# Attention plus two fused MLPs on one core: softmax work of the first two iterations moved between engines and slots

**Trace summary.** How to read it: one execution, slowest core, us unless ns; L and a number is a source line. 1 busy time by engine, 2 the same in 40 slices (tenths; PEclk the granted TensorE clock), 3 DMA queues, 4 the chain that set the end, 5 groups by cost and what they waited for, 6 DMA issues and landing times.

```text
span 1338.9 us, 20349 instructions
## 1 busy us (share of the span) xinstructions
PE 1310.7 (98%) x5792; PEld 1065.6 (80%) x5792; DVE 1057.5 (79%) x1620; ACT 944.5 (71%) x1691; POOL 789.9 (59%) x556
## 2 busy tenths in 40 slices
PE   5989999999999999999999999999999999999998
PEld 4768888888888888888888888888888888888886
DVE  6678878778788787787887878878778788787776
ACT  2567768678677686786776867767768677676666
POOL 2616376574673765746747657467476574674646
PEclk9999999999999999999999999999999999999999
DMA  9002220211202202112022021120220201202000
GB/s 363 17 3 55 61 56 8 63 32 31 63 0 63 55 8 63 29 33 63 0 63 55 8 63 26 36 63 0 63 55 8 63 23 39 52 4 55 2 7 16
DMA packets 26424, 59.11 MB, mean 44 GB/s; under 512 B 6688, under 2 KB 6816, under 8 KB 25760
## 3 DMA queue, kind: packets, MB, share of 16 engines
q1 hardware_dynamic: 26400, 58.81, 15.9%
HBM read 17.89 MB, written 6.29 MB: 18 GB/s over the span
## 4 chain that ended last, share of the span: by engine, by line
PE 95%; DVE 2%; SPq 1%; DMA 1%; ACT 1%; issue 0%; POOL 0%; POOLq 0%; ACTq 0%
PE sums L645 13%; PE sums L641 13%; PE sums L642 13%; PE hidden L641 13%; PE hidden L645 13%; PE hidden L642 13%; PE attn L641 5%; PE attn L645 5%; PE attn L642 5%; SPq L276 1%; DVE probs L522 1%; DMA stages<-kvT 1%; DVE probs L534 0%; DVE neg_max L477 0%; ACT probs L355 0%
## 5 line engine op out<-in xcount | busy, mean ns | idle before, releaser
L335 POOL TENSOR_TENSOR g_lo<-stages,g_hi 128x512 fp32r<-128x512 f32 x384 | 526.2, 1371 | 511.3 <-ACT g_hi L405 509.0
L581 DVE SCALAR_TENSOR_TENSOR g_lo<-hidden,g_hi 128x512 fp32r<-128x512 f32 x384 | 261.6, 681 | 180.4 <-ACT g_hi L419 178.6
L419 ACT ACTIVATE g_hi<-hidden 128x512 fp32r<-128x512 f32 x384 | 230.1, 599 | 234.1 <-PE hidden L645 227.0
L556 DVE SCALAR_TENSOR_TENSOR stages<-stages 128x512 f32<-128x512 f32 x368 | 295.7, 803 | 22.1 <-ACT stages L433 20.5
L573 DVE TENSOR_TENSOR stages<-hidden,stages 128x512 f32<-128x512 f32 x384 | 265.2, 691 | 12.7
L433 ACT ACTIVATE stages<-hidden 128x512 f32<-128x512 f32 x368 | 221.3, 601 | 68.8 <-PE hidden L645 41.0
L405 ACT ACTIVATE g_hi<-stages 128x512 fp32r<-128x512 f32 x384 | 241.8, 630 | 22.6 <-DVE stages L573 22.4
L330 POOL TENSOR_TENSOR pT_lo<-stages,pT_hi 128x512 fp32r<-128x512 f32 x132 | 216.8, 1642 | 0.0
L641 PE MATMUL hidden<-x_hi,w1i_lo 128*128 128x512 f32 x384 | 152.2, 396 | 0.8 <-ACT x_hi L373 0.8
L645 PE MATMUL sums<-g_lo,w2o_hi 128*128 128x512 f32 x384 | 151.9, 395 | 0.8 <-POOL g_lo L335 0.7
L641 PE MATMUL sums<-g_hi,w2o_lo 128*128 128x512 f32 x384 | 151.5, 395 | 1.1 <-ACT stages L413 1.1
(11 more groups left out here) (112 smaller groups left out, 2051.9 us busy)
## 6 DMA issues: line engine op xcount, KB each, us to landing
stages<-stages SPq DMA_DIRECT2D x352, 96.0 KB, 2.1
q_raw<-qT SPq DMA_DIRECT2D x24, 256.0 KB, 2.6
stages<-kvT SPq DMA_DIRECT2D x12, 512.0 KB, 8.8
outT<-stages SPq DMA_DIRECT2D x24, 256.0 KB, 2.0
stages<-w_out SPq DMA_DIRECT2D x2, 1024.0 KB, 14.1
stages<-w_in SPq DMA_DIRECT2D x2, 1024.0 KB, 14.0
stages<-w_inT SPq DMA_DIRECT2D x1, 1024.0 KB, 13.9
probs<-w_sr SPq DMA_DIRECT2D x1, 64.0 KB, 1.8
```

The source lines that it names most:

```text
L335: nc.gpsimd.tensor_tensor(g2_lo[s % RING][:], g2[s % RING], g2_hi[s % RING][:].bitcast(F32), ALU.subtract).then_inc(g2_split, 1)
L419: nc.scalar.activation(g1_hi[s % RING][:], h1[s % HBANKS], ACT.Relu).then_inc(g1_hi_done, 1)
L556: nc.vector.scalar_tensor_tensor(g2[s % RING], g2[s % RING], 1.0, g2[s % RING], ALU.min, ALU.mult).then_inc(bent_done, 1)
L581: nc.vector.scalar_tensor_tensor(g1_lo[s % RING][:], h1[s % HBANKS], 0.0, g1_hi[s % RING][:].bitcast(F32), ALU.max, ALU.subtract).then_inc ...
```

**Starting point.**

| what | value |
|---|---|
| median of 3 runs | 1341.33 us (1340.83 to 1342.65) |
| span of the profiled execution | 1338.9 us |
| TensorE busy | 1310.7 us (98%) |
| VectorE busy | 1057.5 us (79%) |
| ScalarE busy | 944.5 us (71%) |
| GpSimd busy | 789.9 us (59%) |
| share of TensorE in the chain that ended last | 95% |

**Task.**

```python
# q: 12288 x 128, kv: 384 x 32 x 128, all float32
kv_pool = kv.reshape(B, H // 4, 4, W // 4, 4, C).mean(axis=(2, 4))
k = v = kv_pool.reshape(B, -1, C) @ w_sr          # 768 keys
s = (q @ k.T) / sqrt(C)
a = exp(s - s.max(-1)); a /= a.sum(-1) + 1e-9
x = a @ v
h = x @ moe_w_in;  x = maximum(0.01 * h, h) @ moe_w_out          # d_ff = 2048
h = x @ moe2_w_in
g = where(h >= 1, h, where(h <= -1, 0, (h + 1) ** 2 / 4))
out = g @ moe2_w_out                                             # d_ff = 2048
```

**Patch.** Four things are changed, all in the written-out iterations 0 and 1. The normalisation of block 1's last tile goes from VectorE to ScalarE, in slot 6; ScalarE's rounding of block 2's queries goes from slot 6 to slot 7. Of VectorE's transpositions of block 2, tile 1 goes from slot 14 to the end of slot 15 of iteration 0 (behind the low part of block 1's attended values), and tile 2 from slot 0 to slot 1 of iteration 1, so that the row maximum of tile 3 no longer stands behind it. GpSimd's low part of block 3's queries is made ahead of the low part of the second MLP's first slot instead of behind it. In iteration 1 the scores, maxima, exponentials and normalisations of block 3 stand one slot later (a lag of 3 slots instead of 2), and its transpositions too (5 instead of 4).

```diff
-NEXT_BLOCK = {12 + 2 * t: t for t in range(SUB - 2)}
-NEXT_Q_SLOT = 6
-SECOND_SCORE_LAG, SECOND_BLOCK_LAG = 2, 4
+NEXT_BLOCK = {12: 0}
+LAST_NORMALISE_SLOT, NEXT_Q_SLOT = 6, 7
+SECOND_SCORE_LAG, SECOND_BLOCK_LAG = 3, 5
@@ GpSimd
+                    if do.second and s == 0:
+                        split_queries(3)
                     if do.mlp2:
                         n = (j - 1) * FC + s
                         pool.wait_ge(g2_hi_done, n + 1)
                         nc.gpsimd.tensor_tensor(g2_lo[s % RING][:], g2[s % RING],
                                                 g2_hi[s % RING][:].bitcast(F32),
                                                 ALU.subtract).then_inc(g2_split, 1)
-                    if do.second and s == 0:
-                        split_queries(3)
@@ ScalarE
+                        if s == LAST_NORMALISE_SLOT:
+                            normalise(1, SUB - 1)
                         if s == NEXT_Q_SLOT:
                             split_queries(2)
@@ VectorE
                         if s in FIRST_EXP:
                             guard_sum(1, FIRST_EXP[s])
                             invert_sum(1, FIRST_EXP[s])
-                            normalise(1, FIRST_EXP[s])
+                            if FIRST_EXP[s] < SUB - 1:
+                                normalise(1, FIRST_EXP[s])
...
                     elif do.second and s == 0:
-                        transpose_squares(2, SUB - 2)
                         row_max(2, SUB - 1)
...
                     if do.values and s == FC - 1:
                         attended_lo(j + 1)
+                    if do.first and s == FC - 1:
+                        transpose_squares(2, 1)
...
-                        if do.second and s == 3:
-                            transpose_squares(2, SUB - 1)
+                        if do.second and s in (1, 3):
+                            transpose_squares(2, (s + SUB) // 2)
```

**After the run.** About level: a run takes 0.35% less time than it did.

The changed kernel takes 1336.87 us (median of 5 runs, 1335.69 to 1337.74) against 1341.33 us before: 4.46 us less, a ratio of 0.9965 with a 95% interval of 0.9954 to 0.9976. The forecast was 1337.3 us, with a range of 1334.6 to 1340.0. The profiled execution has a span of 1335.9 us instead of 1338.9. It is the slowest of the five runs of the changed kernel (1337.74 us), which is one reason why the spans differ by 3.0 us and the medians by 4.46.

What follows compares the result with a forecast made beforehand. TensorE, busy for 98% of the span, was taken to bound the kernel. Gains of 7.4 us less a new 2.6 us wait leave 4.8, or 3.0 if the clock falls; 4.0 expected: 1337.3 us, range 1334.6 to 1340.0.

Steps and rivals of the forecast that it cites:

- 7.4 us gained ahead of slot 10 of iteration 1: Iterations 0 and 1: normalisation 1.5, low part 0.7, queries 2.9, clock 1.8 and second MLP's first slot 0.5 us.
- The normalisation, 1.5 us: Block 1's last tile: ScalarE, at 0.94 us against VectorE's 2.54, should end it about 1.5 us earlier for idle TensorE.
- Two small waits, 0.7 and 0.5 us: TensorE's 0.7 us wait for the low part behind the moved transposition goes; the second MLP's first-slot wait shrinks by 0.5.
- The wait for block 3's queries, 2.9 us: TensorE's 2.9 us wait goes: the queries are split about 1.3 us earlier and wanted a slot later.
- The new wait in slot 10 of iteration 1, 2.6 us: Block 2's values need the bank of block 3's scores, whose last exponential now comes later; TensorE resumes 2.6 us late.
- The clock, 1.8 us given back: Behind the queries' wait the granted clock was 0.50; about 1.8 us returns, perhaps lost again behind the new wait.
- the two cases: Net gain 4.8 us, or 3.0 us if the new wait pulls the clock down, held almost as likely as not.
- The strongest way to the other side: New wait lowers the clock; queries' and maxima's moves free only half their terms as VectorE stays full: about 1341 us.

**Why the prediction was right.**

The prediction was right in direction, size and mechanism: 4.0 us forecast, 4.46 us measured (1341.33 to 1336.87 us). The main cause of the gain is that TensorE, which sets the time with 98% of the span busy, lost idle time in the first two iterations: its waits there fell from 7.2 to 3.7 us in the profiled executions. The reordering of VectorE's transpositions and maxima and of GpSimd's splits brought most: alone it took the kernel from 1342.0 to 1338.0 us. The normalisation's move to ScalarE brought the rest: alone it took the kernel from 1341.5 to 1339.7 us. The later slots of block 3's softmax (scores to transpositions, the lag) brought nothing measurable on top of these two: with them put back alone the changed kernel took 1336.2 us, against 1336.9 and 1336.3 us in its two measurements. The first two parts add up to more than 4.46 us (4.0 and 1.9 us by the medians); each has an interval of more than 1 us to either side, and with the new order alone four of seven runs had a mean granted clock of 1.000, which no run of the kernel before reached.

The forecast was a sum, 7.4 us gained ahead of slot 10 of iteration 1 and 2.6 us lost there, and then 1.8 us more if the clock fell. The two traces confirm it step by step. The changed kernel's TensorE entered iteration 0 at a point 0.16 us behind the kernel before. It was 7.1 us ahead of it just before the new wait, 4.7 us just behind it, and 3.0 us for the rest of the span, since the clock did fall in that execution. Counted from the start of iteration 0 that is a lead of 4.9 us (forecast 4.8) before the slow clock and of 3.1 us (forecast 3.0) behind it. So the agreement is not a matter of errors that cancelled.

- **The normalisation, 1.5 us.** Right: the idle time of 1.75 us ahead of the transpositions is gone, TensorE gains 1.6 us on the kernel before at that point, and the part alone gained 1.9 us. What made the operation slow the prediction did not say. It was not VectorE's load but GpSimd's 4.99 us subtraction, behind which a 0.62 us operation took 2.54 us. With that subtraction put later and the normalisation left on VectorE, the kernel before took 1339.4 us, against 1342.0 us.
- **Two small waits, 0.7 and 0.5 us.** Right: both (0.7 and 0.6 us) are absent from the trace of the changed kernel.
- **The wait for block 3's queries, 2.9 us, which were to be split 1.3 us earlier and wanted a slot later.** Right: it is absent. The two means overlap: the order alone cuts it to 1.7 us, and the lag alone removes it whole.
- **The new wait in slot 10 of iteration 1, 2.6 us.** Right: 2.22 us in slot 10, and a wait for another exponential, in slot 9, grew from 0.21 to 0.49 us, 2.5 us in all. This is what the lag cost. With the product with the values moved a slot later, the wait went and the time fell to 1334.0 us.
- **The clock, 1.8 us given back and "almost as likely as not" lost again.** Right in size: the slow clock cost 1.6 us between two executions of the changed kernel that agree up to the end of the 2.2 us wait. Behind it the clock stood at 0.50 for some 3 us in one (span 1335.9 us) and stayed at 1.00 in the other (span 1334.5 us), so the program does not settle whether it falls. The forecast of 4.0 us is a mean of the two cases (3.0 and 4.8 us), weighted by a chance that no run had measured. That the median gain of 4.46 us lies between them bears the two cases out, but where between them it fell is in part luck.
- **The strongest way to the other side, near 1341 us**, needed VectorE to stay so full that half of the terms for the queries (2.9 us) and the maxima (0.7 us) were lost, with the clock down again. Half of these two is 1.8 us; taken from the gain of 3.0 us with the clock down, they leave 1.2 us, so the prediction's own terms give 1340.1 us. It did not come: the waits went whole.

What the prediction left unsaid is that one of the four parts was not needed. It summed the lag's gain and its cost in different terms and did not set them side by side: with the new order in place, the lag takes away 1.7 us of wait and puts in 2.5 us, with a chance of a slow clock behind either.

**What to carry to other kernels.**

When one part of a change takes a wait from an engine and another part of it puts one in, set the two side by side, and look first for the wait's own source: rounding the queries a slot earlier gave 1334.3 us without the later slots for block 3, and moving the product that waited gave 1334.0 us with them. An operation that takes four times its usual duration is to be looked up on the other engines' timelines before its work is moved: here a change of order on GpSimd did as much as a move to another engine. A cost of the clock behind a wait of about 2 us should be carried as a chance and not as a certain term, and a single execution of such a kernel does not tell its time.

**What the runs showed of the hardware that was not expected.**

- The granted clock falls to its lower level behind the same idle time in some executions and not in others. Behind a 2.2 us wait for an exponential, it was 0.50 in one execution of the changed kernel and 1.00 throughout in another, and the fall cost 1.6 us. Behind a wait of 1.7 us it fell in the profiled execution of the kernel with the new order alone and stayed up in that of the changed kernel with block 3's slots put back. The eleven runs of the kernel before with only block 3's slots moved fall apart by their mean granted clock: 1338.37 to 1339.71 us at 1.000, 1340.51 to 1341.98 us at 0.999. The Trainium skill, page "TensorE: Matmul & The Clock Gate", section "What's actually happening", says that the chip looks at activity in a free-running window which does not start with the kernel, so that where the clock changes differs from run to run. These runs agree that it differs; the window itself no run here shows.
- VectorE's `tensor_scalar` from one SBUF tile to the same took 2.54 us while GpSimd subtracted 2048 columns in SBUF, and 0.62 us while GpSimd did nothing. In the kernel before, the same operation at 51.15 us, which started just ahead of that subtraction (51.22 us), took 0.62 us as well, so in these two cases the one that started first was not held up.
